# Second network by token halves, its later half inside the next batch's transform

**Profiler page.** How to read it: one execution, slowest core, us unless ns; L and a number is a source line. 1 busy time by engine, 2 the same in 40 slices (tenths; PEclk the granted TensorE clock), 3 DMA queues, 4 the chain that set the end, 5 groups by cost and what they waited for, 6 DMA issues and landing times.

```text
span 1039.6 us, 28911 instructions
## 1 busy us (share of the span) xinstructions
PE 879.3 (85%) x12628; PEld 839.6 (81%) x12628; DVE 608.0 (58%) x1167; ACT 401.2 (39%) x737; POOL 156.0 (15%) x167
## 2 busy tenths in 40 slices
PE   1658789979989899894887898987989779998798
PEld 1558789979979889894876898977989679997698
DVE  6783977858857754434895426745257552476512
ACT  2333417235245254252763215632146321364311
POOL 2024160520701601110351000000000000000000
PEclk9758888979969969797998899988999889998899
DMA  9610651631722701323320101001010010100001
GB/s 314 205 34 21 184 155 44 211 90 43 234 66 87 208 7 55 98 114 94 100 79 11 46 1 39 1 1 46 1 38 1 1 46 1 39 1 1 1 1 39
DMA packets 48847, 71.62 MB, mean 69 GB/s; under 512 B 27393, under 2 KB 38274, under 8 KB 45570
## 3 DMA queue, kind: packets, MB, share of 16 engines
q1 hardware_dynamic: 48722, 69.77, 21.6%
HBM read 61.89 MB, written 7.86 MB: 67 GB/s over the span
## 4 chain that ended last, share of the span: by engine, by line
PE 38%; DVE 12%; ACT 3%; issue 1%; DMA 1%; POOL 0%; SPq 0%; DVEq 0%; POOLq 0%; ACTq 0%
PE psum L1166 16%; PE psum L1174 15%; PE psum L1215 3%; PE psum L1234 2%; DVE gs L1037 2%; DVE cv L1083 1%; DVE cv L1081 1%; DVE gf L1091 1%; PE psum L1157 1%; DVE stats L1124 1%; ACT cv L964 1%; DVE tok L1052 1%; ACT hp L958 1%; DMA tok<-y_scratch 1%; DVE res L1119 1%
## 5 line engine op out<-in xcount | busy, mean ns | idle before, releaser
L1166 PE MATMUL psum<-xs,w 128*128 128x384 f32 x1152 | 215.8, 341 | 23.4 <-DVE xs L1073 14.3
L1166 PEld LDWEIGHTS psum<-xs,w 128*128 128x128 f32 x1152 | 202.4, 190 | 25.8 <-DVE xs L1073 14.4
L1174 PE MATMUL psum<-w,gs 128*128 128x320 f32 x1296 | 207.1, 315 | 16.9 <-DVE gs L1037 16.8
L1174 PEld LDWEIGHTS psum<-w,gs 128*128 128x128 f32 x1296 | 198.8, 193 | 20.2 <-DVE gs L1037 15.2
L1145 DVE SCALAR_TENSOR_TENSOR gs<-psum,gs 128x384 fp32r<-128x384 f32 x80 | 44.6, 558 | 151.6 <-ACT gs L1011 151.6
L1011 ACT ACTIVATE gs<-psum 128x384 fp32r<-128x384 f32 x80 | 39.3, 491 | 157.4 <-PE psum L1166 157.4
L480 DVE TENSOR_TENSOR score<-bank,mask 128x512 f32<-128x512 f32 x48 | 32.0, 687 | 67.2 <-PE bank L710 67.0
L463 DVE TENSOR_TENSOR inv<-inv,outer 128x31 f32<-128x31 f32 (+15 forms) x186 | 64.9, 349 | 6.4
L365 POOL TENSOR_TENSOR xi<-xi,w_end 40x320 f32<-40x320 f32 x44 | 32.1, 751 | 226.8 <-issue 195.6
L461 DVE TENSOR_TENSOR outer<-low,inv 128x31 f32<-128x31 f32 (+15 forms) x186 | 62.1, 334 | 4.3
L685 PE MATMUL bank<-inv_t,rhs 128*80 128x128 f32 x384 | 58.2, 324 | 3.1 <-ACT inv_t L585 2.3
(11 more groups left out here) (119 smaller groups left out, 1471.7 us busy)
## 6 DMA issues: line engine op xcount, KB each, us to landing
kb<-in_kb SPq DMA_DIRECT2D x24, 512.0 KB, 6.1
rt<-in_rt SPq DMA_DIRECT2D x12, 1024.0 KB, 7.0
w_in<-in_w SPq DMA_DIRECT2D x6, 1040.5 KB, 5.0
at<-in_a SPq DMA_DIRECT2D x6, 1024.0 KB, 4.8
zt<-in_vt SPq DMA_DIRECT2D x12, 512.0 KB, 8.5
v_tok<-in_v SPq DMA_DIRECT2D x6, 640.0 KB, 4.3
y_scratch<-y_t SPq DMA_DIRECT2D x48, 80.0 KB
out<-res SPq DMA_DIRECT2D x24, 160.0 KB, 2.1
```

The lines of the kernel that those rows point to most:

```text
L1166: last = mm(ps[6 + half][:, 0:HALF], a[:, 128 * f:128 * f + 128], x[:, HALF * half:HALF * (half + 1)], start=(i == 0), stop=(i == len(ever ...
L1174: last = mm(ps[t][:, 0:DM], gs[:, f % 2, x, 128 * t:128 * t + 128], w[:, y, f, :], start=(f == 0 and i == 0), stop=(f == count - 1 and i = ...
```

**Old kernel.**

| what | value |
| --- | --- |
| time, median of 3 runs (lowest to highest) | 1038.68 us (1038.29 to 1041.67) |
| the profiled execution's own time | 1041.42 us |
| its span, first to last instruction | 1039.6 us |
| PE busy | 879.3 us, 85% of the span |
| DVE, ACT, POOL busy | 608.0, 401.2, 156.0 us |
| granted TensorE clock, mean | 0.901 of full speed |

**Task.**

```python
y = attn(r, k, v, w, a, b)            # a recurrent state per head; (4, 768, 320) after the heads are joined
# first network
h = maximum(y @ w_in, 0)              # 320 -> 1024
c = conv over 3 neighbouring tokens of h, per channel
x = (h * sigmoid(c)) @ w_out          # 1024 -> 320
# transform and norm
u = x + real(fft(fft(x, axis=1), axis=2))     # over the 768 tokens, then over the 320 columns
un = (u - mean(u)) / sqrt(var(u) + 1e-6)      # per token
# second network
out = u + maximum(un @ w_ch1, 0) @ w_ch2      # 320 -> 1280 -> 320
```

**Change tried.** A half `q` is three token tiles: `q = 2b` the first and `q = 2b + 1` the second half of batch b. The second network now runs on one half at a time. Half 2b follows its own norm; half 2b + 1 is written among the first network's end, the transform and the norm of batch b + 1 (the last one, q = 7, stands alone at the end). Its accumulators are banks 0, 3 and 1, its `up` alternates between banks 6 and 7, and it reads the normalised tokens from a buffer of its own, `xn`; its hidden values lie in `hid_1`, those of the first halves in a part of `gs`. The transform uses banks 5, 4 and 2. The columns are transformed one result tile after another. DVE takes the statistics and the mean of each tile for itself. The first two blocks of the next batch's first network (`first_up`) are written before the last blocks of half 2b, and the two table loads on ACT (square root, sigmoid) are written at blocks 2 and 3 of half 2b.

```diff
@@ PE
+        def second_up(q, f):
+            if f == 0:
+                pe.wait_ge(s_nlo, NT * (q // 2) + FOLD * (q % 2 + 1))
...
+                pe.wait_ge(s_hlo, NC * q + f - 1)
+            up(6 + f % 2, w3, xn, f, q % 2, s_hid)
+
+        def second_down(q, f):
+            b, h = q // 2, q % 2
+            pe.wait_ge(s_hlo, NC * q + f + 1)
+            if f == 0:
+
+                pe.wait_ge(s_res, NT * min(b + h, NB - 1) + FOLD)
+                if q:
+                    pe.wait_ge(s_out, FOLD * q)
+            for k in range(FOLD):
+                for m, (x, y) in enumerate(((0, 0), (1, 0), (0, 1))):
+                    last = mm(ps[HALVES[k]][:, 0:DM], hid[h][:, f % 2, x, 128 * k:128 * k + 128], w4[:, y, f, :],
+                              start=(f == 0 and m == 0), stop=(f == NC - 1 and m == 2))
...
+        first_up(0, 0)
+        first_up(0, 1)
         for b in range(NB):
...
+            d0, d1 = 2 * b, 2 * b - 1
+            for f in range(2, NF):
+                first_up(b, f)
+                first_down(b, f - 2)
+            if b:
+                second_up(d1, 0)
+                second_up(d1, 1)
+            first_down(b, NF - 2)
+            first_down(b, NF - 1)
+            if b:
+                second_down(d1, 0)
+                second_up(d1, 2)
+                second_down(d1, 1)
+                second_up(d1, 3)
+                second_down(d1, 2)
...
+            for j in range(FOLD):
+                for dt in range(2):
+                    spectrum(b, 0, j, dt)
+            if b:
+                second_up(d1, 4)
+                second_down(d1, 3)
...
+            if b:
+                second_up(d1, 5)
+                second_down(d1, 4)
...
+            for j in range(FOLD):
...
+                columns(b, MIXED[j], 2 + 128 * j, (0, 1))
+            if b:
+                for f in range(6, 9):
+                    second_up(d1, f)
+                    second_down(d1, f - 1)
+            for t in range(FOLD):
+                turn(b, t)
+            if b:
+                second_up(d1, 9)
+                second_down(d1, 8)
+                second_down(d1, 9)
...
+            second_up(d0, 0)
+            for t in range(FOLD, NT):
+                turn(b, t)
+            for f in range(1, 8):
+                second_up(d0, f)
...
+                second_down(d0, f - 1)
+            if b + 1 < NB:
+                first_up(b + 1, 0)
+            second_up(d0, 8)
+            second_down(d0, 7)
+            second_up(d0, 9)
+            second_down(d0, 8)
+            if b + 1 < NB:
+                first_up(b + 1, 1)
+            second_down(d0, 9)
+        d1 = 2 * NB - 1
+        second_up(d1, 0)
+        for f in range(1, NC):
+            second_up(d1, f)
+            second_down(d1, f - 1)
+        second_down(d1, NC - 1)
@@ DVE
+        def centred(b, t):
+
+            settle()
+            link(nc.vector.bn_stats(stats[:, t, :], rows(b, t)))
+            link(nc.vector.bn_aggr(moments[:, t, :], stats[:, t, :]))
+            nc.vector.tensor_scalar(tok[:, t, 0:DM], rows(b, t), moments[:, t, 0:1], None, ALU.subtract).then_inc(s_un, 1)
...
             for j in range(FOLD):
...
+                mixed(b, j)
+                centred(b, j)
+                if b and j:
+                    hidden_low(d1, 5 + j)
+            for t in range(FOLD, NT):
+                centred(b, t)
+                if b and t == FOLD + 1:
+                    hidden_low(d1, 8)
...
+            for t in range(FOLD):
+                turned_low(b, t)
+            if b:
+                hidden_low(d1, 9)
+                result(d1)
+            hidden_low(d0, 0)
...
+        hidden_low(2 * NB - 1, 0)
+        result(2 * NB - 2)
```

More of the change, by code:

```diff
@@ L991, in _ @@
             folded_high(1)
+            if b:
+                hidden_high(d1, 3)
             folded_high(2)
[L993 to L996, removed]
+            spectrum_high(0, 0)
+            spectrum_high(0, 1)
+            if b:
+                hidden_high(d1, 4)
+            spectrum_high(1, 0)
@@ L997, in _ @@
+            spectrum_high(1, 1)
             if b == 0:
                 take_pieces(len(pieces))
[L1000 to L1012, removed]
+            if b:
+                for f in range(5, 9):
+                    hidden_high(d1, f)
@@ L1014, in _ @@
+        for f in range(8, NC):
+            hidden_high(2 * NB - 2, f)
+        for f in range(NC):
+            hidden_high(2 * NB - 1, f)
     @block.vector
@@ new lines, in result @@
+        def result(q):
+            for k in range(FOLD):
+                b, t = q // 2, FOLD * (q % 2) + k
+                dve.wait_ge(s_ch, FOLD * q + k + 1)
+                u = rows(b, t)
+                nc.vector.scalar_tensor_tensor(u, ps[HALVES[k]][:, 0:DM], rstd[:, b % 2, t:t + 1], u,
+                                               ALU.mult, ALU.add).then_inc(s_out, 1)
+        for k in range(3):
+            rows_low(0, k)
+        for b in range(NB):
+            d0, d1 = 2 * b, 2 * b - 1
@@ L1147, in _ @@
-        for t in range(NT):
-            result(NB - 1, t)
+                mixed(b, j)
[6 more added lines that the diff above has]
+                    hidden_low(d1, 8)
+            nc.vector.tensor_scalar(rstd[:, b % 2, :], moments[:, :, 1], 1e-6, None, ALU.add).then_inc(s_var, 1)
+            for t in range(FOLD):
+                turned_low(b, t)
@@ L1150, in _ @@
+        for f in range(8, NC):
+            hidden_low(2 * NB - 2, f)
+        hidden_low(2 * NB - 1, 0)
+        result(2 * NB - 2)
+        for f in range(1, NC):
+            hidden_low(2 * NB - 1, f)
+        result(2 * NB - 1)
     @block.tensor
@@ L1168, in up @@
             last.then_inc(done, 1)
-        def down(w, f, count, done, tile_done, tiles):
-            for t in tiles:
-                for i, (x, y) in enumerate(((0, 0), (1, 0), (0, 1))):
-                    last = mm(ps[t][:, 0:DM], gs[:, f % 2, x, 128 * t:128 * t + 128], w[:, y, f, :],
-                              start=(f == 0 and i == 0), stop=(f == count - 1 and i == 2))
-                if f == count - 1:
-                    last.then_inc(tile_done, 1)
-            if f < count - 1:
-                last.then_inc(done, 1)
@@ new lines, in columns @@
+        def columns(b, bank, c0, parts):
+            for i in parts:
+                for kt in range(2):
+                    pe.wait_ge(s_flo, 4 * b + 2 * i + kt + 1)
+                    for m, (x, y) in enumerate(((0, 0), (1, 0), (0, 1))):
+                        last = mm(ps[bank][:, 0:ND], ef[:, x, i, kt, c0:c0 + 128], dft_d[:, y, i, kt, :],
+                                  start=(i == 0 and kt == 0 and m == 0), stop=(i == parts[-1] and kt == 1 and m == 2))
+            last.then_inc(s_mix, 1)
@@ L1238, in _ @@
-            for t in range(NT):
-                pe.wait_ge(s_dup, NT * b + t + 1)
-                transposes(t, t, s_unt)
+            pe.wait_ge(s_flo, 4 * b + 2)
+            columns(b, MIDDLE, 0, (0,))
+            for j in range(FOLD):
+                if j == 0:
+                    pe.wait_ge(s_flo, 4 * b + 3)
+                if j == 1:
+                    pe.wait_ge(s_flo, 4 * b + 4)
+                if j == 2:
+                    pe.wait_ge(s_mid, b + 1)
+                columns(b, MIXED[j], 2 + 128 * j, (0, 1))
```

379 lines of the change are left out of this document (229 added, 150 removed).

**Outcome.** Faster: a run takes 5.2% less time than it did.

The changed kernel takes 984.61 us (median of 4 runs, 981.79 to 991.84) against 1038.59; ratio 0.948, interval 0.943 to 0.953. Two later sets gave 0.944 (0.939 to 0.949) and 0.940 (0.935 to 0.946). The prediction said 979 with 973 to 991. The profiled execution's own time is 991.84, the longest of the four runs, its span 990.0 us. Single executions of one kernel spread by 10 us and more (17 of the kernel before took 1031.90 to 1054.19 us), and the ratios leave out those far above the others.

The account below looks back on a forecast made before the run. PE was taken to bound the kernel, with 45.4 us idle and 22.2 us slow running in batches 1 to 3. Span 1039.6 − 67.6 + 3.5 + 1.3 + 0.8 = 977.6, forecast as 979 us, range 973 to 991.

Parts of the forecast that it names:

- Gaps close in batches 1 to 3: PE's waits at last `down` steps, spectrum and transposes go, filled by half 1's steps; 45.4 us of idle PE.
- The thinnest cover: At the norm, half 1's subtraction for `down` of block 8: PE gets there some 2 us later than DVE, no wait.
- Clock and transposes: In batches 1 to 3: granted clock at 0.98 or more, transposes at 0.11 us pace.
- Rival B: Clock falls at seven groups of nine transposes amid other work, costing 13 us: 992; chance 0.05.
- PE's work at full speed, 111.9 us a batch: PE's matmuls and transposes at full clock, 335.7 us for three batches against 403.3, leaving 67.6 us.
- Heads: Heads of batches 1 to 3: PE waits 0.9 us, with 0.2 late 1.1 to 1.2 a batch, 3.5 in all.
- Seam: At the very end, half 7's first `down` waits for half 6's results on DVE: 1.3 us added.
- Batch 0: No half fills its gaps: shorter norm, but later transposes and a half-speed start; +0.8 us, between −1.1 and +1.8.
- Rivals A: Shared ACT and DVE queues bite: late pieces of half 1 hold up the transform, 12 us: 991; chance 0.20.
- C: As rival: half 1 waits for its own batch's transform, so the 19.0 us gap stays: about 1014; chance 0.04.
- D: Half-size steps lose their cover, each of 80 being 1.3 us longer, 104 us: 1083; chance 0.02.
- E: Better: waits at the head vanish and batch 0 gains its 1.1 us: 973 to 974; chance 0.07.

Follow-up runs that it names:

- late_head: Changed kernel with the next batch's blocks 0 and 1 of `up` put back behind the last `down` of half 2b: 993.92 us, ratio 0.946.
- fixed: Changed kernel with three orders mended: block 0's gate split earlier, half 6's results before half 7's first split, batch 0's first tiles split earlier: 973.90 us, ratio 0.933.
- no_cover: Changed kernel with half 7 alone in lockstep, each block's `down` directly behind its own `up`: 1004.97 us, single run.
- norm_grouped: Changed kernel with the norm's statistics, aggregates and means in groups of six tiles again, columns still tile by tile: 981.87 us.
- unmoved: Changed kernel with half 2b + 1 right behind half 2b in its own batch, next batch's blocks 0 and 1 behind both: 1041.83 us, ratio 1.000.

**Why the prediction was right, step by step.**

Mechanism, size and sign held; 984.6 lies 5.6 above the 979 forecast, the two later medians 2.9 and 2.8 above it. The prediction was worked out from the first profile of the kernel before. It took 67.6 − 3.5 − 1.3 − 0.8 = 62.0 us off that profile's C of 477.4, which gives 415.4; three profiles of the changed kernel have 419.3 to 419.6, so C fell by 58 us there, 4 less than forecast. (Against the second profile of the kernel before it fell by 62: that the forecast matches this one is luck, as that kernel's own C moves by 4.3.) By its steps:

- *Gaps close in batches 1 to 3.* Right ahead of the last `down` steps, the spectrum and the transposes, and in the half-size steps; no wait of the transform is left. The thinnest cover was named rightly and had 2.4 us to spare (forecast 2).
- *Clock and transposes.* Right: 1.00 from the third `up` of batch 1 to the end, transposes at 0.10 us (forecast 0.11). Rival B, and behind it the rule of the Trainium skill, "TensorE: Matmul & The Clock Gate", Part 4: PE-mode transpose (that full clock doesn't engage for transposes), found no support: the clock was 1.00 through all groups of nine in batches 1 to 3.
- *PE's work at full speed, 111.9 us a batch.* The term that was mis-sized. PE is busy for 113.1, but 0.3 of that are late steps at the head, counted below. Start to start, a batch of 113.9 less 1.2 at its head leaves 112.7: 0.8 more than forecast, 2.4 in three batches. Half of it is the spectrum. I took 0.185 us for each of its 33 matmuls; the first 18, with three on a single row among them, take 670.66 to 674.52, 3.86 us instead of 3.33, the other 15 2.65 instead of 2.77. The rows of the kernel before had it already (691.62 to 693.08 for the last five of the 18, 1.46 us instead of 0.93), and I didn't read them. The first steps behind the transposes, the single rows and the head's wait take 0.1 longer each, and the transposes 0.15 less.
- *Heads.* Right: from the third `up` to the first `down` 3.69 us for 2.79, 0.90 of wait (0.73 by the profile, which lets the last matmul run on), and 0.3 of late steps; forecast 0.9 and 0.2. late_head shows that moving the blocks is worth 8.2 us, fixed that the wait left was the place of block 0's split, behind block 1's taps and the results.
- *Seam.* 1.25 us, forecast 1.3.
- *Batch 0.* Mis-sized: from columns to second network 15.5 us, forecast 14.4; with the half-speed `up` (2.70 for 1.40) and the transposes (1.76) it costs 2.1 us against before, forecast 0.8, bounds −1.1 to +1.8. The missing 1.1 us is DVE, which now works on the first tiles while POOL still subtracts the last tables:

```profile
572.61 4.63 POOL L937 TENSOR_TENSOR w<-raw,w 128x1280 fp32r<-128x1280 f32 x2 [19.62 <-ACT w L961]
574.59 1.22 DVE L1166 COPY res<-half_row 1x320 f32<-1x320 f32 x1
576.60 0.82 DVE L1173 TENSOR_SCALAR tok<-res,moments 128x320 f32<-128x320 f32 x1
```

The copy takes 0.32 elsewhere and the mean 0.39: 0.9 and 0.4 us lost. POOL's row is two instructions, 3.04 us for 1280 columns and 1.64 for 640, which end at 575.65 and 577.24; the copy ends at 575.81 and the mean at 577.42, 0.2 us behind each. In all ten profiles of kernels that transform the columns one tile after another the copy ends 0.17 or 0.18 us behind POOL's first subtraction, whatever its length; in no_cover, where it began later against it (569.42 + 3.03 = 572.45), it took less:

```profile
571.58 1.05 DVE L1166 COPY res<-half_row 1x320 f32<-1x320 f32 x1
```

In both profiles of the kernel before, where POOL is done when the copy starts, it takes 0.32, and in norm_grouped, whose means come behind all of POOL's subtractions, they aren't longer than elsewhere:

```profile
567.67 1.87 DVE L1251 TENSOR_SCALAR tok<-res,moments 128x320 f32<-128x320 f32 x6
```

The Trainium skill, "SBUF — State Buffer", Who interferes with whom, says that copies and `tensor_scalar` of DVE in a two-port mode share a pair of ports with GpSimd, and that whichever issues first holds it for its whole instruction while the other waits. The rows agree. No run took POOL's work away, so the tie to POOL's instructions is shown by their ends alone, and that a shared port is behind it is argued.

Together 2.4 for PE's work, 1.3 for batch 0 and 0.2 at heads and seam are the 4 us that C lies above the forecast; the rest of the miss is within what A and B spread by. Rivals A, C and D are excluded by the waits, the timelines and unmoved; E didn't come true, but fixed reached it (973.9).

What stays open: why the attention part, the same program in all kernels, ends up to 12 us earlier or later.

**What to carry to other kernels.**

Where one engine sets the end and waits at dependent stages, look for a stage whose work is ready and whose helpers are half idle, cut it so that one step covers one hand-over (here 2.7 us of PE work over 1.3 us of copy and subtraction), and write it into the gaps; neither the cut nor a finer order inside the gap was worth anything measurable alone (ratios 1.000 and 0.998). Count the gap with the low clock behind it, less what a following wait takes up anyway: closing most of 45 us of waits gave back 58 to 62. What is left sits where a queue holds work that nobody waits for ahead of work that somebody does, and reordering it cost nothing and gave 6 us. And read the rows of every kind of instruction: an average over the regular ones missed the odd five.

**What the runs showed of the hardware.**

- A wait of 2.12 us left the clock at 1.00 at one head and took it to 0.56 at another, in the same run (late_head: 16 matmuls in 3.09 and in 4.62 us); with idle times below 0.8 us from batch 1 to the last half it stayed at 1.00 for over 330 us.
- Two DVE instructions stretched from 0.32 and 0.39 to 1.22 and 0.82 us beside subtractions of 1280 and 640 columns on GpSimd, and ended 0.2 us behind them.
- Where matmuls on a single row and on 128 rows alternate, five of 386 columns took 1.45 us start to start at full clock, against 0.93 for five in a run of 128-row ones; the 128-row ones among them took 0.27 each as well. The cause stays open.
